# Attention values in one product a window: both halves of v as weights, both halves of p as moving columns

## What was changed

For each window, the high and low part of v lie side by side as 128 weight columns, and the high and low part of the transposed p as 192 moving columns, so one product gives four quadrants. Two windows share a bank, so the four products take the banks of the transposes and of the scores. ScalarE copies the quadrant hi·hi out; VectorE adds the two mixed quadrants. The transposes come three steps after the scores in place of four, the values five in place of six and in the middle of a step. The waits go with it.

```diff
-TURN_LAG, VALUE_LAG = 4, 6
+TURN_LAG, VALUE_LAG = 3, 5
...
-        v_hi = at("v_hi", place["k_lo"], [P, VRING, NW * D], F32R)
-        v_lo = at("v_lo", place["v_hi"], [P, VRING, NW * D], F32R)
+        v_split = at("v_split", place["k_lo"], [P, VRING, NW, 2, D], F32R)
...
+        pt = at("pt", place["prob_rows"], [P, NW, 2, WQ], F32R)
...
+        p_pair = ctx.enter_context(nc.psum_tensor("p_pair", [P, 2 * 512], F32))
+        p_turn, p_score = p_pair[:, 0:512], p_pair[:, 512:1024]
...
 # ScalarE, take_head
-                act.activation(x_raw[part:part + D, h // 2, :], p_turn[0:D, 0:TOK],
-                               ACT.Copy).then_inc(head_taken, 1)
+                act.activation(x_raw[part:part + D, h // 2, :].rearrange("p (b w q) -> p b w q", b=2, w=HALF),
+                               products_of[0:D, :, :, 0, :], ACT.Copy).then_inc(head_copied, 1)
...
 # VectorE
+            def add_head(g, h):
+                part = D * (h % 2)
+                x = x_raw[part:part + D, h // 2, :].rearrange("p (b w q) -> p b w q", b=2, w=HALF)
+                dve.wait_ge(head_copied, g - HEADS + 1)
+                dve.tensor_tensor(x, products_of[0:D, :, :, 1, :], x, ALU.add).then_inc(head_added, 1)
+                dve.wait_ge(head_added, g - HEADS + 1)
+                dve.tensor_tensor(x, products_of[D:P, :, :, 0, :], x, ALU.add).then_inc(head_taken, 1)
...
                         for h in after(k, 2):
                             normalise(g0 + h, probs)
+                    if attention:
+                        for h in after(k, VALUE_LAG):
+                            add_head(g0 + h, h)
                     if kind == "up":
                         leaky(FB * t + f, f, first)
...
 # TensorE, score
                 pe.wait_ge(masked, g)
+                pe.wait_ge(head_taken, g if h == 0 else g - 1)
...
             def values(g, h):
                 pe.wait_ge(pt_lo_done, g + 1)
+                pe.wait_ge(masked, g + 2 if h < HEADS - 1 else g + 1)
                 for w in range(NW):
-                    vh = v_hi[:, h % VRING, w * D:(w + 1) * D]
-                    vl = v_lo[:, h % VRING, w * D:(w + 1) * D]
-                    cols = slice(w * WQ, (w + 1) * WQ)
-                    o = p_turn[0:D, cols]
-                    pe.matmul(o, vh, pt_hi[:, cols], start=True, stop=False)
-                    pe.matmul(o, vh, pt_lo[:, cols], start=False, stop=False)
-                    last = pe.matmul(o, vl, pt_hi[:, cols], start=False, stop=True)
+                    o = [p_turn, p_score][w // HALF][:, w % HALF * 2 * WQ:(w % HALF + 1) * 2 * WQ]
+                    last = pe.matmul(o, v_split[:, h % VRING, w].rearrange("p a d -> p (a d)"),
+                                     pt[:, w].rearrange("p a q -> p (a q)"), start=True, stop=True)
...
 # TensorE, up and down_first: values(g, h) now comes inside a step, before chunk KC // 2
                 for c in chunks:
+                    for g, h in between if c == KC // 2 else ():
+                        values(g, h)
```

More of the change, by code:

```diff
@@ L84 @@
 SCORES_AT = [2, 5, 8, 11, 14, 17, 20, 23]
-TURN_LAG, VALUE_LAG = 4, 6
+TURN_LAG, VALUE_LAG = 3, 5
+HALF = NW // 2
 LAST_UP = STEPS.index(("up", FB - 1))
@@ L159, in build @@
         k_lo = at("k_lo", place["qk_hi"], [P, 2, NW * WK], F32R)
-        v_hi = at("v_hi", place["k_lo"], [P, VRING, NW * D], F32R)
-        v_lo = at("v_lo", place["v_hi"], [P, VRING, NW * D], F32R)
-        score_rows = at("score_rows", place["v_lo"], [P, NW, WK])
+        v_split = at("v_split", place["k_lo"], [P, VRING, NW, 2, D], F32R)
+        score_rows = at("score_rows", place["v_split"], [P, NW, WK])
         prob_rows = at("prob_rows", place["score_rows"], [P, NW, WK])
-        pt_hi_first = at("pt_hi", place["prob_rows"], [P, TOK], F32R)
-        pt_lo_first = at("pt_lo", place["pt_hi"], [P, TOK], F32R)
-        mask = at("mask", place["pt_lo"], [WQ, NW + 1, WK], mybir.dt.bfloat16)
+        pt = at("pt", place["prob_rows"], [P, NW, 2, WQ], F32R)
+        mask = at("mask", place["pt"], [WQ, NW + 1, WK], mybir.dt.bfloat16)
         ident = at("ident", place["mask"], [WQ, WQ])
@@ L180, in build @@
         zeros = g_lo[:, 0, :]
-        turned_first = [at("turned_first0", place["prob_rows"], [P, TOK]), at("turned_first1", place["pt_hi"], [P, TOK])]
+        turned_first = [at("turned_first0", place["prob_rows"], [P, TOK]), at("turned_first1", place["prob_rows"] + TOK * 4, [P, TOK])]
         blocks = w_raw[:, :, :].rearrange("p r (b n) -> p (r b) n", n=2 * P)
@@ L208, in build @@
         p_y = [ps(f"p_y{i}") for i in range(KC)]
-        p_score = ps("p_score")
-        p_turn = ps("p_turn")
+        p_pair = ctx.enter_context(nc.psum_tensor("p_pair", [P, 2 * 512], F32))
+        p_turn, p_score = p_pair[:, 0:512], p_pair[:, 512:1024]
         up_bank = [[p_score, p_turn], p_h]
@@ L217, in build @@
         scores, probs = score_rows[0:WQ], prob_rows[0:WQ]
-        pt_hi, pt_lo = pt_hi_first[:, :], pt_lo_first[:, :]
+        products_of = p_pair[:, :].rearrange("p (b n) -> p b n", b=2)[:, :, 0:HALF * 2 * WQ].rearrange(
+            "p b (w a q) -> p b w a q", w=HALF, a=2)
         score_bank, turn_bank = [p_score, p_y[0]], [p_turn, p_y[1]]
@@ L237, in build @@
         turned, pt_hi_done, pt_lo_done = sem("turned"), sem("pt_hi_done"), sem("pt_lo_done")
-        head_ready, head_taken = sem("head_ready"), sem("head_taken")
+        head_ready, head_copied, head_added, head_taken = (
+            sem("head_ready"), sem("head_copied"), sem("head_added"), sem("head_taken"))
         x_hi_done, x_lo_done = sem("x_hi_done"), sem("x_lo_done")
@@ L467, in split_kv @@
                 pool.tensor_tensor(k_lo[:, h % 2, :], raw[:, KO:VO], qk_hi[:, h % 2, KO:VO], ALU.subtract)
-                pool.tensor_tensor(v_lo[:, h % VRING, :], raw[:, VO:QKV], v_hi[:, h % VRING, :],
-                                   ALU.subtract).then_inc(kv_lo_done, 1)
+                pool.tensor_tensor(v_split[:, h % VRING, :, 1, :], raw[:, VO:QKV].rearrange("p (w d) -> p w d", w=NW),
+                                   v_split[:, h % VRING, :, 0, :], ALU.subtract).then_inc(kv_lo_done, 1)
             def split_weights(i):
@@ L594, in split_group @@
                 act.activation(qk_hi[:, h % 2, :], raw[:, 0:VO], ACT.Copy)
-                act.activation(v_hi[:, h % VRING, :], raw[:, VO:QKV], ACT.Copy).then_inc(qkv_hi_done, 1)
+                act.activation(v_split[:, h % VRING, :, 0, :], raw[:, VO:QKV].rearrange("p (w d) -> p w d", w=NW),
+                               ACT.Copy).then_inc(qkv_hi_done, 1)
             def split_weights(i):
@@ L612, in split_turned @@
                 act.wait_ge(turned, g + 1)
-                act.activation(pt_hi, p_turn[:, 0:TOK], ACT.Copy).then_inc(pt_hi_done, 1)
+                act.activation(pt[:, :, 0, :], p_turn[:, 0:TOK].rearrange("p (w q) -> p w q", w=NW),
+                               ACT.Copy).then_inc(pt_hi_done, 1)
             def copy_turned_first(h):
@@ L881, in split_turned @@
                 dve.wait_ge(pt_hi_done, g + 1)
-                dve.tensor_tensor(pt_lo, p_turn[:, 0:TOK], pt_hi, ALU.subtract).then_inc(pt_lo_done, 1)
+                dve.tensor_tensor(pt[:, :, 1, :], p_turn[:, 0:TOK].rearrange("p (w q) -> p w q", w=NW), pt[:, :, 0, :],
+                                  ALU.subtract).then_inc(pt_lo_done, 1)
+            def add_head(g, h):
[5 more added lines that the diff above has]
+                dve.tensor_tensor(x, products_of[D:P, :, :, 0, :], x, ALU.add).then_inc(head_taken, 1)
             def split_head_first(h):
@@ L1191, in values, with up @@
                 pe.wait_ge(pt_lo_done, g + 1)
+                pe.wait_ge(masked, g + 2 if h < HEADS - 1 else g + 1)
                 for w in range(NW):
-                    vh = v_hi[:, h % VRING, w * D:(w + 1) * D]
-                    vl = v_lo[:, h % VRING, w * D:(w + 1) * D]
-                    cols = slice(w * WQ, (w + 1) * WQ)
-                    o = p_turn[0:D, cols]
-                    pe.matmul(o, vh, pt_hi[:, cols], start=True, stop=False)
-                    pe.matmul(o, vh, pt_lo[:, cols], start=False, stop=False)
-                    last = pe.matmul(o, vl, pt_hi[:, cols], start=False, stop=True)
+                    o = [p_turn, p_score][w // HALF][:, w % HALF * 2 * WQ:(w % HALF + 1) * 2 * WQ]
+                    last = pe.matmul(o, v_split[:, h % VRING, w].rearrange("p a d -> p (a d)"),
+                                     pt[:, w].rearrange("p a q -> p (a q)"), start=True, stop=True)
                 last.then_inc(head_ready, 1)
-            def up(t, f, first=False, chunks=range(KC)):
+            def up(t, f, first=False, chunks=range(KC), between=()):
                 n = FB * t + f
@@ L1222, in up, with down_first @@
                     last.then_inc(h_ready, 1)
-            def down_first(t, f, first=False):
+            def down_first(t, f, first=False, between=()):
                 n = FB * t + f
@@ L1308, in tile @@
```

(7 more changed lines are left out.)

## The computation

```python
for c in range(S // 32):                       # chunk of 32 queries
    k_full = concat(mem_k, k[16 before .. 8 after the chunk]); v_full likewise
    a = softmax(q_c @ k_full.T / 8)
    out[c] = a @ v_full
x = out as (3072, 512)
h = x @ w_in;  x = (max(h, 0) + alpha * min(h, 0)) @ w_out      # first block
h = x @ w_in2; return (h * sigmoid(1.702 * h)) @ w_out2         # second block
```

## Where the time went without the edit

| what | value |
|---|---|
| median of 3 runs | 1141.03 us (1139.07 to 1141.48) |
| the profiled execution | 1138.24 us |
| its span in the profile | 1136.6 us |
| TensorE matmul busy | 1121.4 us (99%) |
| VectorE busy | 817.5 us (72%) |
| ScalarE busy | 556.1 us (48%) |
| GpSimd busy | 544.1 us (48%) |
| TensorE's share of the chain that ended last | 94% |

### Its profile

How to read it: one execution, slowest core, us unless ns; L and a number is a source line. 1 busy time by engine, 2 the same in 40 slices (tenths; PEclk the granted TensorE clock), 3 DMA queues, 4 the chain that set the end, 5 groups by cost and what they waited for, 6 DMA issues and landing times.

```text
span 1136.6 us, 18841 instructions
## 1 busy us (share of the span) xinstructions
PE 1121.4 (99%) x6615; PEld 1031.2 (91%) x6615; DVE 817.5 (72%) x1188; ACT 556.1 (49%) x1210; POOL 544.1 (48%) x435
## 2 busy tenths in 40 slices
PE   8899999999999999999999999999999999999997
PEld 7799999999999999999999998888888888888886
DVE  7787676676775775865764526569877788797678
ACT  7664565565564655554653325424434354245330
POOL 5793563654663654654644414336323354334234
PEclk9899999999999999999999999999999999999999
DMA  9341343553444444532426027666688666667455
GB/s 280 128 158 43 125 159 126 174 167 136 165 165 161 169 161 143 168 128 89 146 86 249 2 67 270 192 196 193 188 278 260 199 187 199 189 221 241 151 165 167
DMA packets 84878, 190.11 MB, mean 167 GB/s; under 512 B 5952, under 2 KB 11072, under 8 KB 84800
## 3 DMA queue, kind: packets, MB, share of 16 engines
q1 hardware_dynamic: 67648, 151.29, 42.0%
q10 hardware_dynamic: 17152, 37.75, 9.6%
HBM read 147.07 MB, written 41.94 MB: 166 GB/s over the span
## 4 chain that ended last, share of the span: by engine, by line
PE 94%; DVE 2%; ACT 1%; issue 1%; DMA 0%; POOL 0%; POOLq 0%; SPq 0%; DVEq 0%
PE p_y L1236 8%; PE p_y L1238 8%; PE p_y L1237 8%; PE p_h L1218 8%; PE p_h L1220 8%; PE p_h L1219 8%; PE p_y L1248 6%; PE p_y L1246 6%; PE p_y L1247 6%; PE p_h L1248 3%; PE p_h L1246 3%; PE p_h L1247 3%; PE p_score L1162 2%; PE p_turn L1179 2%; PE p_score L1248 2%; PE p_turn L1248 2%
## 5 line engine op out<-in xcount | busy, mean ns | idle before, releaser
L559 POOL TENSOR_TENSOR gs_lo<-hidden,gs_hi 128x1024 fp32r<-128x1024 f32 x60 | 154.5, 2579 | 273.8 <-ACT gs_hi L774 273.8
L480 POOL TENSOR_TENSOR g_lo<-g_raw,g_hi 128x384 fp32r<-128x384 f32 x112 | 122.5, 1094 | 224.6 <-ACT g_hi L648 224.5
L1236 PE MATMUL p_y<-g_hi,w_hi 128*128 128x384 f32 x512 | 177.0, 346 | 0.1
L1218 PE MATMUL p_h<-x_hi,w_hi 128*128 128x384 f32 x504 | 172.6, 342 | 0.0
L1238 PE MATMUL p_y<-g_hi,w_lo 128*128 128x384 f32 x512 | 172.1, 336 | 0.0
L1237 PE MATMUL p_y<-g_lo,w_hi 128*128 128x384 f32 x512 | 172.0, 336 | 0.0
L1220 PE MATMUL p_h<-x_hi,w_lo 128*128 128x384 f32 x504 | 168.7, 335 | 0.0
L1219 PE MATMUL p_h<-x_lo,w_hi 128*128 128x384 f32 x504 | 168.6, 334 | 0.0
L648 ACT ACTIVATE g_hi<-g_raw 128x384 fp32r<-128x384 f32 x128 | 67.2, 525 | 182.1 <-DVE g_raw L903 181.5
L901 DVE TENSOR_SCALAR g_raw<-p_h,alpha_sb 128x384 f32<-128x384 f32 x126 | 77.3, 613 | 76.9 <-PE p_h L1220 76.1
L1246 PE MATMUL p_y<-gs_hi,down_ring 128*128 128x512 f32 x336 | 130.9, 390 | 1.0 <-DVE rest L1022 1.0
(11 more groups left out here) (167 smaller groups left out, 2661.2 us busy)
## 6 DMA issues: line engine op xcount, KB each, us to landing
up_ring<-pairs SPq DMA_DIRECT2D x84, 512.0 KB, 3.7
down_ring<-pairs SPq DMA_DIRECT2D x84, 512.0 KB, 3.7
pairs<-pair_split ACTq DMA_DIRECT2D x16, 1024.0 KB, 5.0
qkv_raw<-qkv SPq DMA_DIRECT2D x28, 576.0 KB, 3.9
qkv_other<-qkv SPq DMA_DIRECT2D x28, 576.0 KB, 3.7
pairs<-pair_split ACTq DMA_DIRECT2D x16, 768.0 KB, 3.8
w_ring<-weights SPq DMA_DIRECT2D x16, 512.0 KB, 5.4
w_raw<-halves ACTq DMA_DIRECT2D x16, 512.0 KB, 5.7
```

Of the source, the lines that this page charges most:

```text
L480: pool.tensor_tensor(g_lo[:, f % GRING, :], g_raw[:, f % 2, :], g_hi[:, f % GRING, :], ALU.subtract).then_inc(g_lo_done, 1)
L559: pool.tensor_tensor(gs_lo[:, j], source, gs_hi[:, j], ALU.subtract).then_inc(gs_lo_pool, 1)
L1218: pe.matmul(o, w_hi[:, f, cols], x_hi[:, c, :], start=(c == 0), stop=False)
L1236: pe.matmul(o, w_hi[:, f, cols], g_hi[:, s, :], start=(f == 0), stop=False)
```

## A guess before measuring

The prediction took TensorE to bound the kernel. Stalls of 56 to 112 us minus 14 us saved on products gave about 70 us slower at the middle; it named 1207 us, range 1160 to 1245 us.

## Measured

Slower: a run takes 4.6% more time than it did.

The changed kernel takes 1192.59 us (median of 4 runs, 1191.23 to 1193.5) against 1140.05 us beside it: ratio 1.0459, 95% interval 1.044 to 1.0478, so 52.5 us slower.

The account below looks back on a forecast made before the run.

Parts of the forecast that it names:

- TensorE is the bound, and what it loses is the end's loss: TensorE, busy almost throughout, bounds the kernel: time that leaves it leaves the end, and a new wait lengthens it.
- The saving of the products: Four 192-column products replace a head's twelve value products on TensorE: about 0.25 us saved a head, 14 us over 56 heads.
- The stall where an up step follows the scores: TensorE stalls about 2 us, up to 3: scores to additions' end takes 8.6 us, against about 6.7 us of TensorE work.
- the additions would also hold up the leaky step ahead of the scores: On VectorE the additions push the previous leaky step back, which lengthens TensorE's stall from about 2 to up to 3 us.
- The other half of the heads: Heads without an up step after the scores: TensorE stalls 0 to 1 us, more where weight units share VectorE.
- The prediction's total of 56 to 112 us of stall: TensorE's stalls of 2 to 4 us for two heads, over 28 pairs of heads, before the 14 us saving.
- The way to the other side: ScalarE and VectorE regain order, transposes find probabilities ready, only saved products count: about 1126 us; chance of faster 0.10.

## Afterwards

### Why the prediction was right, and what its terms were off by

**The main cause.** The kernel became slower because two additions, 1.1 us of VectorE a head, were put on the way that lets TensorE go on. With these additions left out and all else of the change kept, the kernel took 1138.8 us against 1139.6 us for the kernel before beside it; with one of the two left out 1156.8 us; with both in place 1192.6 us. Idle time of TensorE ahead of the transposes went 14.2, 31.2 and 55.9 us along with it (2.9 us before the change).

**TensorE is the bound, and what it loses is the end's loss.** Right. It was busy 99% of the span before and 94% after, with nearly the same busy time (1121.4 and 1123.4 us), and 53.0 us of new idle time ahead of the transposes stand beside 52.5 us of measured loss (55.3 us between the profiled executions). The near match hides two smaller terms of opposite sign, below.

**The saving of the products, put at 14 us.** Mis-sized by little. Four products of 192 columns took 0.42 us from the first to the next larger product (379.32 to 379.74 us) where twelve took 0.68 us, 0.26 us a head. What came through was about 12 us by the kernel without additions, about 10 us by the sum over the changed kernel's trace.

**The stall where an up step follows the scores, put at 2 to 3 us.** The way was as told: scores, mask, leaky step, the copy of its result on ScalarE, exponentials, normalisation, additions, transposes. In the stall of the timeline after it took 8.95 us from the end of the scores, forecast 8.6, and TensorE had 6.95 us of products for it, forecast 6.7. ScalarE and VectorE work through their lists in order; in the trace ScalarE's copy of the quadrant hi·hi was done by 382.8 us and the first addition still began at 383.94 us, as the normalisation ended. The Trainium skill (TensorE: Matmul & The Clock Gate, "Architectural detail: the array is 16× 32×32, not 1× 128×128") says that both engines take their work strictly first in, first out, and the trace agrees. With ScalarE's copy put ahead of the exponentials and the same additions ahead of the normalisation for every second head, the kernel took 1174.4 us, so the order in half of the heads accounts for 18 of the 52 us (14 us of it stall; fewer stretches under full clock go with it). The size was at or under the low edge: the four long stalls of a tile measured 1.46 to 2.15 us, 1.75 us in the mean. The forecast that the additions would also hold up the leaky step ahead of the scores came true (it began at 375.00 us, as they ended at 374.96), but the stall behind it was 2.15 us and not 3.

**The other half of the heads, put at 0 to 1 us.** Within that, at its low end: in the tile of the timeline three of the four had no stall, one had 0.56 us. The prediction's total of 56 to 112 us of stall therefore came out just under its lower end, at 53 us. Its sum gives a loss of 70 us, near 1211 us; it named 1207; the loss measured was 52.5 us.

**A term that the sum lacked: the clock.** The prediction reckoned idle time alone. The stalls also let the granted clock fall to half, mostly once a tile, which took about 12 us by the stretches under full clock; with one addition or none the clock stayed at full after the start. So the forecast came as near as it did in part by luck: the stall was put 31 us too high at its middle (84 us against 53), and the clock that was left out made up for about 12 us of that.

**The way to the other side,** that ScalarE and VectorE would regain order under the new lags and leave only the saving, near 1126 us: the runs speak against it. The new lags alone, with the old products, cost 7.4 us. The old lags were no way out either: with the additions kept and the lags of four and six steps put back the kernel took 1251.3 us, as the scores, whose bank the new products share, then wait for the additions (79.6 us). Without additions the kernel still took 1171.7 us at the old lags, with 32.1 us of waits of the scores for the copy on ScalarE. That second coupling was not in the prediction, and my expectation for that run (1124 to 1130 us) missed it.

**Left open:** whether a place for the additions exists that keeps the products' 12 us. Moving them for every second head gave back 18 of 52 us. The transposes wait for the additions at all because they write a bank that holds half of the products; no run gave the products a bank of their own.

### What to carry to other kernels

Work taken off the bounding engine is paid for by what the others must now do before it may go on: add up the way from its last product to the next that depends on it, in the order of each engine's list, and set it against the products that it has meanwhile. An engine busy 72% of the time can still be the one that is late. Where new results share a bank with something else, ask which wait comes with the bank, at the lags before and after.

### What the hardware showed beyond that

The granted clock fell to half after 4 us in which TensorE was busy 1.84 us (1.06 and 0.78 in the windows shown); the longest single stall there was 2.15 us. The Trainium skill (TensorE: Matmul & The Clock Gate, "What's actually happening") describes a gate with two states, half and full, set by how busy the engine has been; the levels 0.50 and 1.00 of the windows agree. What makes it fall behind some of these stalls and not behind others was not measured.

An instruction of VectorE can take twice its time beside GpSimd. In the timeline after, the split of q (64x384) took 1.17 us where others took 0.55, with a GpSimd instruction that started with it:

```profile
415.83 0.76 POOL L504 TENSOR_TENSOR w_raw<-w_raw 128x256 f32<-128x256 f32 x1
415.84 1.17 DVE L858 TENSOR_TENSOR qk_hi<-qkv_raw,qk_hi 64x384 fp32r<-64x384 f32 x1
```

In one of the two buffers its mean rose from 0.69 us before (130 to 580 us) to 1.38 us after (140 to 620 us), and with the lags alone changed it is 1.16 us (140 to 580 us), with the old lags and the rest of the change 0.75 us. So two thirds of the rise, 0.47 us, come with the shorter lags by themselves. The Trainium skill (SBUF — State Buffer, "Who interferes with whom") says that a VectorE instruction with two inputs from SBUF contends with a GpSimd one that reads SBUF; these rows agree, but no run took the GpSimd instruction away. The slower split adds VectorE time to heads that were late already. Its share of the loss was not measured; the kernel with the lags alone has most of the rise and lost 7.4 us in all.
